# Expert weights loaded during attention, and a new order and buffer for the angles at the start of mixing

## What was changed

The `stage` buffer and its semaphores exist from the start, and SyncE issues the first expert's 8 pieces in the last four pairs of attention. ScalarE casts the first piece ahead of its routing work, and VectorE makes three instead of two low parts in the routing block. In mixing, ScalarE writes the turns into `angle` and no longer into `z[0]`, so `turn` waits for the sine of two tiles before and `waves` for the low part. GpSimd makes the first `wt_lo`. The column tiles 0, 1 and 2 come later in ScalarE's order, 1 and 2 later in VectorE's, and both do a tile's turn and reduction before the split of z. TensorE runs 48 and 16 matmuls on a bf16 identity around the first transpose, and transposes the next tile in the middle of theta.

```diff
@@ -253,6 +253,10 @@
                 load_v(pair + 2)
             if pair >= 2:
                 store_rows(pair - 2)
+
+            if pair >= NPAIRS // 2:
+                for r in range(2 * pair - NPAIRS, 2 * pair - NPAIRS + 2):
+                    load_expert(sp, r)
         for pair in range(NPAIRS - 2, NPAIRS):
             store_rows(pair)
 
@@ -618,10 +622,10 @@
 
 WARM_UP = 72
 
-EARLY_PIECES = 2
-
-
-def expert_weights(nc, ctx):
+EARLY_PIECES = 3
+
+
+def expert_weights(nc, ctx, stage, s_st):
 
     def sb(name, shape, dt=F32):
         return ctx.enter_context(nc.sbuf_tensor(name, shape, dt))
@@ -629,11 +633,9 @@
     def sem(name):
         return ctx.enter_context(nc.semaphore(name))
 
-    stage = sb("stage", [P, NP, PIECE])
     w_hi = [sb(f"w_hi{n}", [P, NP, PIECE], F32R) for n in range(2)]
 
     w_lo = [sb("w_lo0", [P, NP, PIECE], F32R)]
-    s_st = [sem(f"e_st{r}") for r in range(NP)]
     s_wh = sem("e_wh")
     s_wlv = sem("e_wlv")
     s_wlp = sem("e_wlp")
@@ -711,11 +713,6 @@
     s_exp = sem("r_exp")
     block = ctx.enter_context(nc.Block())
 
-    @block.sync
-    def _(sp):
-        for r in range(NP):
-            load_piece(sp, w1, w2, stage, s_st, 0, r)
-
     @block.gpsimd
     def _(pool):
         pool.wait_ge(s_ch, 1)
@@ -734,13 +731,17 @@
 
     @block.scalar
     def _(act):
+        def piece_high(r):
+            act.wait_ge(s_st[r], 16)
+            nc.scalar.copy(w_hi[0][:, r, :], stage[:, r, :]).then_inc(s_wh, 1)
+
+        piece_high(0)
         act.wait_ge(s_lines, 1)
         nc.scalar.copy(keep_row[:], rows[0]).then_inc(s_srow, 1)
         act.wait_ge(s_dif, 1)
         nc.scalar.activation(expo[:], expo[:], ACT.Exp).then_inc(s_exp, 1)
-        for r in range(NP):
-            act.wait_ge(s_st[r], 16)
-            nc.scalar.copy(w_hi[0][:, r, :], stage[:, r, :]).then_inc(s_wh, 1)
+        for r in range(1, NP):
+            piece_high(r)
 
     @block.vector
     def _(dve):
@@ -1180,6 +1181,7 @@
     s_zl = sem("m_zl")
     s_wth = sem("m_wth")
     s_wtl = sem("m_wtl")
+    s_wtl0 = sem("m_wtl0")
     s_y = sem("m_y")
     s_u = sem("m_u")
     s_ch = sem("m_ch")
@@ -1203,7 +1205,10 @@
 
     def columns_done(engine, i):
 
-        engine.wait_ge(s_wtl, i + 1)
+        if i == 0:
+            engine.wait_ge(s_wtl0, 1)
+        else:
+            engine.wait_ge(s_wtl, i)
 
     @block.sync
     def _(sp):
@@ -1245,6 +1250,9 @@
 
         for c in range(8):
             gather(c)
+
+        pool.wait_ge(s_wth, 1)
+        nc.gpsimd.tensor_tensor(wt_lo[0][:], raw_of(0)[1], wt_hi[0][:].bitcast(F32), ALU.subtract).then_inc(s_wtl0, 1)
         for c in range(NC):
             if c == 0:
                 pool.wait_ge(s_gated, 1)
@@ -1290,13 +1298,15 @@
             q = c % 2
             act.wait_ge(s_th, c + 1)
             if c >= 2:
-                act.wait_ge(s_zl, 2 * c - 2)
-            nc.scalar.activation(z[0][q][:], theta[q][:], ACT.Identity, bias=rounder[:],
+                act.wait_ge(s_sin, 3 * c - 4)
+            nc.scalar.activation(angle[q][:], theta[q][:], ACT.Identity, bias=rounder[:],
                                  scale=0.15915494309189535).then_inc(s_turn, 1)
 
         def waves(c):
             q = c % 2
             act.wait_ge(s_r, 4 * c + 4)
+            if c >= 2:
+                act.wait_ge(s_zl, 2 * c - 2)
             nc.scalar.activation(z[1][q][:], angle[q][:], ACT.Sin).then_inc(s_sin, 1)
             nc.scalar.activation(z[0][q][:], angle[q][:], ACT.Abs).then_inc(s_sin, 1)
             act.wait_ge(s_sin, 3 * c + 2)
@@ -1308,21 +1318,20 @@
         act.wait_ge(s_c, 2)
         nc.scalar.activation(sine[:], half_pi[:], ACT.Sin).then_inc(s_sine, 1)
         x_high(0)
-        columns_high(0)
         for c in range(NC):
             if c + 1 < NC:
                 x_high(c + 1)
+            turn(c)
+            if c == 0:
+                columns_high(0)
+            if c >= 1:
+                waves(c - 1)
+            if c + 3 < NC:
+                gated(c + 3)
             if c >= 2:
                 z_high(c - 2)
-            if c == 0:
-                columns_high(1)
-            turn(c)
-            if c + 3 < NC:
-                gated(c + 3)
-            if c >= 1:
-                waves(c - 1)
-            if c == 1:
-                columns_high(2)
+            if c in (2, 3):
+                columns_high(c - 1)
             if c >= 9:
                 columns_high(c - 6)
         z_high(NC - 2)
@@ -1359,7 +1368,7 @@
 
         def reduce_angle(c):
             q = c % 2
-            turns = z[0][q]
+            turns = angle[q]
             dve.wait_ge(s_turn, c + 1)
             nc.vector.tensor_scalar(turns[:], turns[:], ROUNDER, None, ALU.subtract).then_inc(s_r, 1)
             dve.wait_ge(s_r, 4 * c + 1)
@@ -1369,8 +1378,6 @@
             nc.vector.scalar_tensor_tensor(theta[q][:], turns[:], -TWO_PI_LO, theta[q][:], ALU.mult,
                                            ALU.add).then_inc(s_r, 1)
             dve.wait_ge(s_r, 4 * c + 3)
-            if c >= 2:
-                dve.wait_ge(s_sin, 3 * c - 4)
             nc.vector.tensor_scalar(angle[q][:], theta[q][:], BELOW_PI, -BELOW_PI, ALU.min, ALU.max).then_inc(s_r, 1)
 
         def add_x(n):
@@ -1395,20 +1402,17 @@
         gated(0)
         x_low(0)
         gated(1)
-        columns_low(0)
         gated(2)
         for c in range(NC):
             if c + 1 < NC:
                 x_low(c + 1)
             if c >= 9:
                 add_x(c - 9)
-            if c == 1:
-                columns_low(1)
+            reduce_angle(c)
             if c >= 2:
                 z_low(c - 2)
-            reduce_angle(c)
-            if c == 2:
-                columns_low(2)
+            if c in (3, 4):
+                columns_low(c - 2)
             if c >= 9:
                 columns_low(c - 6)
         z_low(NC - 2)
@@ -1445,21 +1449,23 @@
             pe.wait_ge(s_gated, c + 1)
             transpose(x_tok[:, c, :], c)
 
-        def project(dst, k, done):
+        def project(dst, k, done, between=None):
             pe.wait_ge(s_xl, k + 1)
             for d in range(KD):
+                if d == KD // 2 and between is not None:
+                    between()
                 for n, (a, w) in enumerate(PARTS):
                     last = nc.tensor.matmul(dst[:], (xt_hi, xt_lo)[a][k % 2][:, d * P:(d + 1) * P],
                                             (wm_hi, wm_lo)[w][:, d, :], start=d == 0 and n == 0,
                                             stop=d == KD - 1 and n == 2)
             last.then_inc(done, 1)
 
-        def angles(c):
+        def angles(c, between=None):
             if c == 0:
                 pe.wait_ge(s_wlo, 2)
             if c >= 2:
                 pe.wait_ge(s_r, 4 * c - 4)
-            project(theta[c % 2], c, s_th)
+            project(theta[c % 2], c, s_th, between)
 
         def from_tile(n, s):
 
@@ -1493,15 +1499,17 @@
                 pe.wait_ge(s_o, n - 1)
             project(ch[n % 2], NC + n, s_ch)
 
+        def keep_clock(times):
+            for n in range(times):
+                nc.tensor.matmul(y[3][:, 0:P], ident_b[:], ident_b[:], start=True, stop=True)
+
+
+        keep_clock(48)
         turn_x(0)
-        angles(0)
-        turn_x(1)
-        turn_x(2)
-        angles(1)
-        turn_x(3)
-        angles(2)
-        turn_x(4)
-        angles(3)
+        keep_clock(16)
+
+        for c in range(4):
+            angles(c, lambda: turn_x(c + 1))
 
         for s in range(T + 2):
             for n in range(3):
@@ -1537,6 +1545,7 @@
             return whole.enter_context(nc.sbuf_tensor(name, shape, dt))
 
         ident = sb("ident", [P, P])
+        ident_b = sb("ident_b", [P, P], BF16)
         pos = sb("pos", [P, NC], U32)
         gate = sb("gate", [P, NC])
         chunk_tab = sb("chunk_tab", [P, 2, E], I32)
@@ -1545,12 +1554,13 @@
         s_clear = whole.enter_context(nc.semaphore("s_clear"))
         s_w = whole.enter_context(nc.semaphore("s_w"))
         with ExitStack() as tokens:
+            stage = tokens.enter_context(nc.sbuf_tensor("stage", [P, NP, PIECE], F32))
+            s_st = [tokens.enter_context(nc.semaphore(f"e_st{r}")) for r in range(NP)]
             routed = ExitStack()
             x_all = routed.enter_context(nc.sbuf_tensor("x_all", [P, T, B * DM], F32, side="right"))
             zeros = routed.enter_context(nc.sbuf_tensor("zeros", [P, DM], F32, side="right"))
             x_in = tokens.enter_context(nc.sbuf_tensor("x_in", [P, 2, DM], F32))
             first = tokens.enter_context(nc.sbuf_tensor("first", [P, GATHERED], U32))
-            ident_b = tokens.enter_context(nc.sbuf_tensor("ident_b", [P, P], BF16))
             s_first = tokens.enter_context(nc.semaphore("s_first"))
             s_xin0 = [tokens.enter_context(nc.semaphore(f"s_xin0{j}")) for j in range(2)]
             s_rows = tokens.enter_context(nc.semaphore("s_rows"))
@@ -1572,8 +1582,9 @@
```

(11 more changed lines are left out.)

## The computation

```python
# attention, B=2, H=8, S=768, D=64; result reshaped to x (B, 768, 512)
mask = q_bucket[..., :, None] == k_bucket[..., None, :]
scores = np.where(mask, q @ k^T / 8, -1e9); attn = softmax(scores); x = attn @ v
# experts, E=8, F=1024: e is the argmax of the logits, or the previous e where the local gate is >= 0.5
out[b, s] = p[e] * (np.maximum(x[b, s] @ w1[e], 0.0) @ w2[e])
# mixing
theta = x @ w_theta
zr, zi = x * np.cos(theta), x * np.sin(theta)
y = einsum('ts,bsd->btd', w_tok_r, zr) + einsum('ts,bsd->btd', w_tok_i, zi)
u = x + y
result = u + np.maximum(u @ w_ch, 0.0)
```

## Baseline

| | before |
|---|---|
| time, median of 3 runs | 681.84 us |
| time of the profiled execution | 681.08 us |
| its span | 678.9 us |
| TensorE (PE) busy | 629.3 us, 93% |
| VectorE (DVE) busy | 400.9 us, 59% |
| ScalarE (ACT) busy | 355.7 us, 52% |
| GpSimd (POOL) busy | 250.1 us, 37% |
| mean granted clock of TensorE | 0.972 of full speed |
| DMA | 99.16 MB, mean 146 GB/s |

### One profiled run, no edit

How to read it: one execution, slowest core, us unless ns; L and a number is a source line. 1 busy time by engine, 2 the same in 40 slices (tenths; PEclk the granted TensorE clock), 3 DMA queues, 4 the chain that set the end, 5 groups by cost and what they waited for, 6 DMA issues and landing times. The chain is left out here.

```text
span 678.9 us, 10538 instructions
## 1 busy us (share of the span) xinstructions
PE 629.3 (93%) x3728; PEld 498.9 (73%) x3729; DVE 400.9 (59%) x730; ACT 355.7 (52%) x534; POOL 250.1 (37%) x206
## 2 busy tenths in 40 slices
PE   3899999999999996699999999999479999999998
PEld 1666667667666663599899889989357888878886
DVE  6667878777877754773444345432278777632422
ACT  3776777776776773553465345431267766430200
POOL 5743618163452000287642563260426433100000
PEclk9999999999999998689999999999699999999999
DMA  9203351708163603797976665510552002422101
GB/s 299 89 1 90 151 167 75 247 18 265 42 223 122 220 13 101 255 370 260 383 246 219 245 216 198 204 63 21 185 183 78 16 0 95 154 94 66 74 32 62
DMA packets 57275, 99.16 MB, mean 146 GB/s; under 512 B 17040, under 2 KB 23184, under 8 KB 57232
## 3 DMA queue, kind: packets, MB, share of 16 engines
q1 hardware_dynamic: 54704, 90.47, 38.9%
q0 software_dynamic: 2240, 7.34, 3.1%
q10 hardware_dynamic: 288, 0.79, 0.3%
HBM read 69.23 MB, written 29.36 MB: 145 GB/s over the span
## 5 line engine op out<-in xcount | busy, mean ns | idle before, releaser
L401 DVE TENSOR_REDUCE scores<-scores 128x1 f32<-128x768 f32 x96 | 92.7, 966 | 40.9 <-PE scores L519 39.6
L342 ACT COPY probs_t<-turned 128x768 f32<-128x768 f32 x96 | 76.6, 798 | 60.5 <-PE turned L528 60.2
L350 ACT ACTIVATE probs<-scores,bias,scale 128x768 f32<-128x768 f32 x96 | 95.3, 993 | 13.1 <-DVE bias L408 12.6
L966 POOL TENSOR_TENSOR w_lo<-stage,w_hi 128x1024 fp32r<-128x1024 f32 x28 | 77.4, 2794 | 67.2 <-ACT w_hi L961 63.1
L528 PE MATMUL turned<-ident,probs 128*128 128x128 f32 x576 | 80.4, 277 | 5.2 <-ACT probs_t L342 5.2
L528 PEld LDWEIGHTS turned<-ident,probs 128*128 128x128 f32 x576 | 67.9, 142 | 14.5 <-issue 11.7
L1085 PE MATMUL up<-xt_hi,w_hi 128*128 128x256 f32 x256 | 73.1, 286 | 1.9 <-DVE xt_lo L1025 1.9
L1085 PE MATMUL up<-xt_lo,w_hi 128*128 128x256 f32 x256 | 73.0, 285 | 0.0
L1085 PE MATMUL up<-xt_hi,w_lo 128*128 128x256 f32 x256 | 73.0, 285 | 0.0
L540 PE MATMUL pv<-probs_t,v_in 128*64 128x384 f32 x384 | 72.1, 498 | 0.0
L519 PE MATMUL scores<-k_aug,q_aug 76*128 76x384 f32 x192 | 60.2, 395 | 7.6 <-DVE k_aug L394 5.2
(11 more groups left out here) (186 smaller groups left out, 1244.1 us busy)
## 6 DMA issues: line engine op xcount, KB each, us to landing
stage<-in_w SPq DMA_DIRECT2D x64, 512.0 KB, 4.7
x_slots<-zeros SPq DMA_DIRECT2D x7, 1024.0 KB, 8.5
y_slots<-zeros SPq DMA_DIRECT2D x7, 1024.0 KB, 10.5
wt_raw<-in_w_tok SPq DMA_DIRECT2D x9, 768.0 KB, 4.4
q_raw<-in_qT SPq DMA_DIRECT2D x16, 384.0 KB, 5.2
k_raw<-in_kT SPq DMA_DIRECT2D x14, 384.0 KB, 6.3
x_in<-x_slots SPq DMA_DIRECT2D x8, 512.0 KB, 6.0
y_slots<-y_out SPq DMA_DIRECT2D x16, 256.0 KB, 4.8
```

Of the source, the lines that this page charges most:

```text
L342: nc.scalar.copy(probs_t[j % 2][:, a, :, t % 3 * P:(t % 3 + 1) * P].rearrange("k (b n) q -> k b n q", b=2), turned[:, :, 0:HALF].rearrange ...
L350: nc.scalar.activation(probs[g % 3][:].rearrange("p (b n) -> p b n", b=2), scores[g % 2][:, :, 0:HALF], ACT.Exp, bias=bias[:, pair, a, t:t ...
L401: nc.vector.tensor_reduce(neg_max[g % 2], scores[g % 2][:, :, 0:HALF], AX.XY, ALU.max, negate=True).then_inc(s_neg, 1)
L966: name.tensor_tensor(w_lo[w][:, r, :], stage[:, r, :], w_hi[w][:, r, :].bitcast(F32), ALU.subtract).then_inc(done, 1)
```

## Forecast, written ahead of the run

It took TensorE to bound the span around the change except at the starts of the experts and of mixing. Gains of 0.7 + 2.5 + 1.7 - 0.4 = 4.5 us gave 677.3 us, range 674.0 to 680.0.

## Timing with the edit

About level: a run takes 0.34% less time than it did.

The changed kernel takes 678.67 us, the median of 12 runs (676.47 to 679.88); the kernel before took 681.31 us in the 12 runs beside it. The ratio is 0.9966, with a 95% interval of 0.9951 to 0.998: 0.34% faster, about 2.3 us where 4.5 were forecast, and inside the range given. The profiled execution took 679.24 us with a span of 677.2 us (before: 678.9 us), so the two traces differ by 1.7 us.

What follows compares the result with a forecast made beforehand.

Steps and rivals of the forecast that it cites:

- The first wt_lo: Start of mixing: the first wt_lo, whose kind takes 1.67 us on the chain, leaves VectorE for GpSimd; gain 1.7 us.
- The new order: Start of mixing: turning overlaps with theta, but two other column tiles that TensorE soon needs are delayed; counted as nothing net.
- The filler matmuls: Start of mixing: run while TensorE would wait, they raise the clock; first theta 3.00 instead of 5.46 us; gain 2.5 us.
- The earlier weights: Start of the experts: one low part fewer on VectorE there, second xt_lo ends at 288.30 instead of 289.04; gain 0.7 us.
- The 0.4 us taken off for VectorE beside GpSimd: Start of mixing: an estimated loss of 0.4 us because VectorE is slowed beside GpSimd.
- Once TensorE saturates, what is gained stays to the end: From theta at 515.08 us in mixing TensorE is continuous, so the whole 4.5 us gain was to last.
- The slower outcome that was feared: Start of mixing: extra matmuls provoke longer low clock over the four first thetas, costing 7.4 us: 684.7 us; slower: chance 0.05.
- The milder miss: Start of mixing: column tiles left on ScalarE and VectorE come too late; only about 1.5 us remains, 680.3 us.

## Looking back

### Why the prediction was right, and where its terms were wrong

The direction and the range were right: 678.67 us lies between 674.0 and 680.0. The expected 4.5 us became about 2.3, and the terms of the sum met it partly by chance: of its four terms two have the right size for another reason than the one given and two came to little or nothing, and one gain and two losses were not seen.

**Main cause.** The kernel is faster because TensorE gets its work earlier at the start of mixing. In the trace it reached its continuous run 4.1 us sooner, counted from mixing's first cast to the first group of 18 matmuls of the token product y (42.23 us before, 38.11 after). It kept 1.24 us of that: 1.2 went, up to the first product with w_ch, mostly to VectorE's new order at the last tile, and 1.6 to that product, which ran at half clock. Mixing had also begun 0.46 us earlier, of which 0.38 us were there when routing began, which makes the 1.7 us between the spans. What carries this is the rest of the change in mixing, the order and the move to GpSimd together: without filler the kernel took 676.38 us, 0.9933 of before; with the first expert's loads put back it was still faster, 679.54 us or 0.9976; and the filler alone in the kernel before made that slower, 1.0033.

A rival is the clock. In the kernel before it fell a second time, and in the changed kernel it stayed at 1.00 there. Windows of the kernel before:

```profile
506.00:510.00 4.00, 2.93 (x10) 0.82 0.29 94
510.00:514.00 4.00, 3.45 (x13) 0.75 0.00 0
```

The fall came only in the three kernels in which VectorE makes the first wt_lo. But the chain of waits before runs over VectorE and ScalarE from 495 to 515 us, so TensorE's pace didn't set when its continuous run began.

**The first wt_lo (the low part of the first column tile) moved to GpSimd, forecast 1.7 us: the size was met by luck.** The 1.7 us were read from a wt_lo that stands on the chain of waits, but that is the second tile's, which stayed on VectorE. The first was made at 492.94 us, after 3.62 us of idle time and off the chain, so in the old order this trace shows nothing for the move to win. In the new order it has worth: ScalarE makes the high part 3 us later, and with the low part on VectorE, behind the second tile's angle, the stretch to the 18 y products took 2.0 us longer (40.44 us against 38.48, both without filler matmuls). In time this is not shown: that kernel has 0.9987 (0.9962 to 1.0013), and one without it, on the same chip but with three loads moved as well, has 0.9988. No run has the move in the old order.

**The new order, forecast at nothing net: near in sum, wrong in both parts.** The kernel with this order but with neither filler nor that move has 40.44 us where the kernel before has 42.23: 1.8 us won. It was said that what the order wins by turning tiles amid theta is lost on the column tiles that come later. The second and third column tiles did come later, and TensorE, which first needs them in the second and third step of its loop, waited only 0.6 us for a low part there. The loss came 50 us later. VectorE now reduces the last tile's angle ahead of a split of z that it used to do while it waited for theta, so from the start of that tile's turn on ScalarE to the load of the next column tile it takes 11.83 us (566.74 to 578.57) and not 10.76 (571.32 to 582.08). That is 1.1 us, and all eight kernels with the new order have 11.8 to 11.9 us there. Won and lost make 0.7 us in the trace; the time of that kernel, 0.9987 of before, doesn't tell it from nothing. Which of the order, the angle buffer and the turning amid theta gives the 1.8 us was not taken apart.

**The filler matmuls, 48 ahead of the first transpose of mixing and 16 behind it, forecast 2.5 us: the worst term.** The clock did what was forecast: in the changed kernel the first theta's matmuls start 0.23 us apart and not 0.43. But without either filler the kernel takes 676.38 us (0.9933 of before, against 0.9966 with both), and both fillers alone in the kernel before make it slower, 1.0033 (1.0008 to 1.0057). In all four profiled kernels with both, a copy on ScalarE starts 2.3 to 2.6 us after the transposes that it waits for have ended, and the profile names no releaser. In three of these it is the first copy; TensorE then idles some 3 us, its clock falls to half again, and the stretch to the 18 y products is 1.0 to 1.1 us longer than in the same kernel without filler. In the changed kernel it is the second copy, and the stretch is 38.1 us, where two kernels without filler have 38.5 and 38.0. With only the 48 ahead of the transpose (676.06 us, 0.9924) or only the 16 behind it (676.49 us, 0.9926) that stretch is 36.5 and 36.7 us, 1.3 to 2.0 us shorter than without any, in one trace each; in time they are not told from the kernel without filler. So the slow clock's price was sized about right by the traces, and both fillers together gave it away. That both together are slower than either or none is shown; by what path they delay ScalarE's copy is open.

The rule of the Trainium skill, page "TensorE: Matmul & The Clock Gate", section "What's actually happening", is that half clock is the resting state and activity lifts it. The traces agree: at 484 to 487 us, with the filler and the first transpose, the changed kernel runs at a granted 0.50, and at 487 to 488 us it is 0.96.

**The earlier weights, forecast 0.7 us: less than half of it came, and it went again.** The first product with the experts' weights starts 0.67 us earlier (288.43 us and not 289.10), but routing had begun 0.38 us earlier, so 0.29 us are left for the change: the wait for the second low part fell from 1.88 to 1.33 us, and the transposes came 0.26 us later. The stretch at half clock behind that product was not there this time, so the first eviction was 2.2 us ahead. Windows from 290 to 294 us, before and after:

```profile
290.00:294.00 4.00, 4.00 (x23) 0.57 0.98 349
```

```profile
290.00:294.00 4.00, 4.00 (x36) 1.00 0.99 369
```

Then ScalarE waited 3.23 us for a piece of the second expert, and its copies of the second unit's transposed tokens were 0.46 us ahead, little more than the 0.38 us that routing had started with. With the loads put back alone the kernel took 679.54 us (0.9976, 0.9954 to 0.9999) against 0.9966 with them early; the trace shows the time from routing to mixing 0.7 us shorter, not longer. The low clock behind the first product comes and goes without the loads: it was absent with them put back as well. Freeing the DMA engines for the routing stage (their share fell from 0.74 to 0.19) doesn't help while the second expert's pieces are asked for only after it. Asking for three of them there, in the kernel without filler, didn't help either: 678.58 us, as the gather of the first tokens then landed 2 us later.

**The 0.4 us taken off for VectorE beside GpSimd** had no row behind it. In the changed kernel the operation that met GpSimd's first wt_lo took 0.80 us and not 0.43, which is 0.4 us; in the kernel without filler the same operation took 1.97. Its size was met, and by luck, as it depends on when the two meet.

**"Once TensorE saturates, what is gained stays to the end": wrong, and the step that cost most.** The column tiles 7, 8 and 9 share one buffer and follow each other at 7.4 to 7.8 us each: 4.1 to 4.5 for the load, 1.49 and 1.77 for the two parts. This chain, and not TensorE, releases the first product with w_ch. Its first load came 3.51 us earlier and its end 3.35 us, where TensorE was 4.6 us earlier, so TensorE idled 1.80 us ahead of that product and not 0.60. In all kernels with the new order the stretch from the 18 y products to it is about 1.0 us longer than before or more (82.4 to 83.4 us against 81.41). Behind the idle time the product ran at half clock in the changed kernel, 4.55 us and not 3.00. That loss isn't the idle time's alone: without filler TensorE idled as long, and the product took 3.01 us. Of the kernels with the new order only the two with both fillers and nothing in the gap lost it; the reason is open.

**The slower outcome that was feared** was a clock that stays low through the first thetas because of the extra matmuls. It is what the fillers did in part in three kernels, for 1.0 us and not 7.4. The milder miss, column tiles that come too late so that about 1.5 us remain, is nearer to what came: it was the tiles behind the last theta that did.

### What to carry to other kernels

Time won at the start of a stage is kept only up to the next serial chain that doesn't hang on the faster engine: follow the chain of waits to the end of the kernel, and look for a buffer that is loaded, split and loaded again. A new order has to be read at every place where it applies: here it won 1.8 us at the first tiles and lost 1.1 us at the last, where the old order had filled a wait. Before an operation's time is put into a sum, make sure that the row on the chain is this operation and not the next of its kind. Filler for the clock should be measured piece by piece: either 48 or 16 matmuls shortened the start of mixing by 1.3 to 2.0 us in the trace here, and both together cost about 2 us in time.

### What the runs showed of the hardware

An operation of VectorE that subtracts a constant within one SBUF buffer took 0.43 us alone and 3.18 us beside two products on GpSimd, in the kernel with the first wt_lo on VectorE. It started at 502.90 and ended at 506.08 us, 0.3 us after GpSimd's two products ended (503.26 + 2.52 = 505.78). Without filler, where GpSimd makes the first wt_lo, the same kind of operation took 1.97 us (498.38 to 500.35 us), ending 0.3 us behind the wt_lo (496.57 + 3.50 = 500.07); in the changed kernel it took 0.80 us and ended at 499.89 us, 0.3 us behind it as well (496.10 + 3.51 = 499.61). These look like full waits, and not like a slower rate. The rows of the kernel without filler, VectorE and GpSimd:

```profile
498.38 1.97 DVE L1373 TENSOR_SCALAR angle<-angle 128x512 f32<-128x512 f32 x1
```

```profile
496.57 3.50 POOL L1255 TENSOR_TENSOR wt_lo<-wt_raw,wt_hi 128x1536 fp32r<-128x1536 f32 x1 [4.56 <-ACT wt_hi L1270]
```

The Trainium skill, page "SBUF — State Buffer", section "SBUF: two separate sides", says so: the two engines share one pair of ports, and an instruction that takes it holds it until it is done. The ends of these operations agree.

The granted clock didn't follow the length of an idle time alone: TensorE idled 1.7 to 1.8 us ahead of the product with w_ch in the kernel with and in the kernel without filler, and its clock fell to 0.64 from 602 to 606 us in the first and stayed at 1.00 in the second.
